# The mean of squares in linear attention by plain fp32 matmuls instead of a rounded part and a remainder

## The edit

The squares, `sq`, go to TensorE as they are, in plain fp32, and so does `head_mean`. ScalarE's second, rounded square, VectorE's subtraction (step O of its queue) and two semaphores fall away. S has two matmuls instead of four.

```diff
-    head_mean = at("head_mean", [P, P], F32R, c_at + 512)
+    head_mean = at("head_mean", [P, P], F32, c_at + 512)
...
                 elif step[0] == "S":          # TensorE
                     pe.wait_ge(o_copied, n + 1)
-                    pe.wait_ge(sq_ready, n + 1)
-                    for i, m in enumerate((use.sq_hi, use.sq_lo)):
-                        for o, tile in zip(banks, two(m[:, :])):
-                            mm = nc.tensor.matmul(o, head_mean[:, :], tile, start=(i == 0), stop=(i == 1))
+                    pe.wait_ge(sq_full, n + 1)
+                    for o, tile in zip(banks, two(use.sq[:, :])):
+                        mm = nc.tensor.matmul(o, head_mean[:, :], tile, start=True, stop=True)
                     mm.then_inc(ss_done, 1)
...
                     nc.scalar.activation(halves(sq[:, :]), u, ACT.Square).then_inc(sq_full, 1)
-                    nc.scalar.activation(halves(sq_hi[:, :]), u, ACT.Square).then_inc(sq_hi_ready, 1)
...
-                elif step[0] == "O":          # VectorE
-                    dve.wait_ge(sq_full, n + 1)
-                    dve.wait_ge(sq_hi_ready, n + 1)
-                    nc.vector.tensor_tensor(sq_lo[:, :], sq[:, :], sq_hi[:, :].bitcast(F32),
-                                            ALU.subtract).then_inc(sq_ready, 1)
...
-            for step in "T0 T1 W0 O0 O1 T2 G N0 T3 M0 N1 M1 O2 O3 W1 N2 M2 X0 N3 M3".split():
+            for step in "T0 T1 W0 T2 G N0 T3 M0 N1 M1 W1 N2 M2 X0 N3 M3".split():
...
                     if more:
-                        if n == 1:
-                            attention("O0", b + 1)
                         if n == 3:
                             attention("T2", b + 1)
-                        if n == 4:
-                            attention("O2", b + 1)
...
-                        if n == 2:
-                            attention("O1", b + 1)
...
-                        if n == 5:
-                            attention("O3", b + 1)
```

More of the change, by code:

```diff
@@ L244, in split_precision_mlp_kernel @@
         qT_done, qT_hi_ready, qT_ready = sem("qT_done"), sem("qT_hi_ready"), sem("qT_ready")
-        o_done, o_copied, sq_hi_ready = sem("o_done"), sem("o_copied"), sem("sq_hi_ready")
-        sq_full, sq_ready, ss_done = sem("sq_full"), sem("sq_ready"), sem("ss_done")
+        o_done, o_copied = sem("o_done"), sem("o_copied")
+        sq_full, ss_done = sem("sq_full"), sem("ss_done")
         ln_ready, rinv_ready, rsq_ready, ms_used = (sem(n) for n in ("ln_ready", "rinv_ready", "rsq_ready", "ms_used"))
@@ L934, in attention @@
                 t_ps, u = use.t_ps, use.u_ps[:, :, 0:HALF]
-                qT_hi, sq, sq_hi, rinv, nt = use.qT_hi, use.sq, use.sq_hi, use.rinv, use.nt
+                qT_hi, sq, rinv, nt = use.qT_hi, use.sq, use.rinv, use.nt
                 if step[0] == "T":
@@ L1322, in attention @@
                 t_ps, qT_hi, qT_lo = use.t_ps, use.qT_hi, use.qT_lo
-                sq, sq_hi, sq_lo, rinv, nt = use.sq, use.sq_hi, use.sq_lo, use.rinv, use.nt
+                rinv, nt = use.rinv, use.nt
                 if step[0] == "T":
@@ L1517, in split_y @@
                                         ALU.subtract).then_inc(y_ready, 1)
-            nc.vector.memset(head_mean[:, :].bitcast(F32), 0.0).then_inc(mean_zeroed, 1)
+            nc.vector.memset(head_mean[:, :], 0.0).then_inc(mean_zeroed, 1)
             nc.vector.memset(kv_hi[:, :, :].bitcast(F32), 0.0).then_inc(consts_ready, 1)
@@ L1526, in _ @@
                 s = slice(half * D, (half + 1) * D)
-                nc.vector.memset(head_mean[s, s].bitcast(F32), 1.0 / D).then_inc(consts_ready, 1)
+                nc.vector.memset(head_mean[s, s], 1.0 / D).then_inc(consts_ready, 1)
             dve.wait_ge(consts_ready, CONSTS)
-            for step in "T0 T1 W0 O0 O1 T2 G N0 T3 M0 N1 M1 O2 O3 W1 N2 M2 X0 N3 M3".split():
+            for step in "T0 T1 W0 T2 G N0 T3 M0 N1 M1 W1 N2 M2 X0 N3 M3".split():
                 if step[0] == "W":
```

## The program it belongs to

```python
def _attn_ref(q, k, v, g_norm):            # (8, 8, 576, 64)
    kv = np.einsum('bhsd,bhse->bhde', k, v)
    out = np.einsum('bhsd,bhde->bhse', q, kv)
    rms = np.sqrt(np.mean(out * out, axis=-1, keepdims=True) + 1e-06)
    return (out / rms * g_norm).astype(np.float32)

x = attn_out.transpose(0, 2, 1, 3).reshape(B * S, H * D)
h = np.maximum(np.maximum(x @ w1, x @ w2), x @ w3)      # 512 -> 768
x = h @ w_out                                           # 768 -> 512
h = x @ w_in                                            # 512 -> 2048
g = s * np.maximum(h, 0.0) ** 2 + b
out = g @ moe2_w_out                                    # 2048 -> 512
```

## Baseline

| | before |
|---|---|
| median of 3 runs | 1494.4 us (1494.17 to 1494.89) |
| the profiled execution | 1494.49 us, span 1492.4 us |
| TensorE matmul busy | 1418.2 us, 95% |
| VectorE busy | 966.1 us, 65% |
| ScalarE busy | 718.2 us, 48% |
| chain that ended last: TensorE | 85% |
| chain that ended last: VectorE | 8% |

### Its profile

The page is one execution under the profiler, slowest core; times in us unless marked ns, Lnnn a source line. Parts: engine busy times, 40 slices in busy tenths (PEclk is TensorE's granted clock), DMA queues, the critical chain, the costliest instruction groups (busy, mean ns, idle before and its releaser), DMA issues.

```text
span 1492.4 us, 23966 instructions
## 1 busy us (share of the span) xinstructions
PE 1418.2 (95%) x8676; PEld 1315.3 (88%) x8676; DVE 966.1 (65%) x1471; ACT 718.2 (48%) x1299; POOL 233.9 (16%) x175
## 2 busy tenths in 40 slices
PE   5589999999999999999799999999998999999999
PEld 5579999899999999999689898898987989898897
DVE  5976666666666668988865373654778465484752
ACT  4445554555555535555445363553655345262450
POOL 5910101010100141332700000000171000000000
PEclk9689999999999999999899999999999999999999
DMA  8222223133132044444301111010340312213111
GB/s 243 67 73 73 84 68 105 52 94 104 59 86 81 33 138 150 165 189 155 143 29 57 44 55 70 28 56 36 107 149 20 120 50 77 77 49 126 49 36 64
DMA packets 124826, 129.16 MB, mean 87 GB/s; under 512 B 52032, under 2 KB 88896, under 8 KB 124736
## 3 DMA queue, kind: packets, MB, share of 16 engines
q1 hardware_dynamic: 124736, 127.95, 26.3%
HBM read 85.46 MB, written 42.47 MB: 86 GB/s over the span
## 4 chain that ended last, share of the span: by engine, by line
PE 85%; DVE 8%; issue 2%; ACT 2%; POOL 2%; SPq 0%; DMA 0%; DVEq 0%; ACTq 0%
PE pair L628 30%; PE pair L811 22%; PE pair L891 9%; PE pair L890 9%; PE pair L889 9%; PE pair L620 2%; PE pair L656 1%; PE pair L651 1%; PE pair L669 1%; DVE block_sb L1734 1%; DVE first_nt L1347 1%; DVE h_lo L1454 1%; DVE first_qT_lo L1332 1%; ACT first_qT_hi L944 1%; POOL win_sum L521 1%
## 5 line engine op out<-in xcount | busy, mean ns | idle before, releaser
L628 PE MATMUL pair<-x_hi,w_hi 128*128 128x288 f32 x1008 | 307.7, 305 | 35.9 <-DVE c L1396 16.3
L628 PE MATMUL pair<-x_lo,w_hi 128*128 128x288 f32 x1008 | 301.0, 299 | 0.0
L628 PE MATMUL pair<-x_hi,w_lo 128*128 128x288 f32 x1008 | 300.0, 298 | 0.0
L811 PE MATMUL pair<-y_hi,win_hi 128*128 128x384 f32 x672 | 228.0, 339 | 13.8 <-ACT s_sb L1212 9.6
L628 PEld LDWEIGHTS pair<-x_hi,w_hi 128*128 128x128 f32 x1008 | 192.5, 191 | 43.7 <-DVE c L1396 21.6
L891 PE MATMUL pair<-wo_hi,g_lo 128*128 128x512 f32 x576 | 228.7, 397 | 0.0
L890 PE MATMUL pair<-wo_lo,g_hi 128*128 128x512 f32 x576 | 227.5, 395 | 0.0
L811 PE MATMUL pair<-y_hi,win_lo 128*128 128x384 f32 x672 | 227.4, 338 | 0.0
L811 PE MATMUL pair<-y_lo,win_hi 128*128 128x384 f32 x672 | 227.3, 338 | 0.0
L889 PE MATMUL pair<-wo_hi,g_hi 128*128 128x512 f32 x576 | 226.5, 393 | 0.0
L628 PEld LDWEIGHTS pair<-x_lo,w_hi 128*128 128x128 f32 x1008 | 193.2, 192 | 0.0
(11 more groups left out here) (150 smaller groups left out, 2224.2 us busy)
## 6 DMA issues: line engine op xcount, KB each, us to landing
y_raw<-y_scratch SPq DMA_DIRECT2D x12, 1536.0 KB, 6.8
h_scratch<-h_sb SPq DMA_DIRECT2D x24, 576.0 KB, 3.3
h_raw<-h_scratch SPq DMA_DIRECT2D x6, 2304.0 KB, 9.1
q_in<-in_q_dram SPq DMA_DIRECT2D x64, 144.0 KB, 2.6
y_scratch<-y_sb SPq DMA_DIRECT2D x12, 768.0 KB, 3.8
part_scratch<-out_sb SPq DMA_DIRECT2D x36, 256.0 KB, 2.0
out_sb<-part_scratch SPq DMA_DIRECT2D x36, 256.0 KB, 2.6
out_dram<-out_sb SPq DMA_DIRECT2D x36, 256.0 KB, 2.0
```

The costliest lines, as they stand in the source:

```text
L628: mm = nc.tensor.matmul(bank, w[:, kt, :], m[:, kt, :], start=start and kt == 0 and n == 0, stop=kt == kts - 1 and n == 2, skip_group_chec ...
L811: mm = nc.tensor.matmul(bank, wt[i][:, w, kt, :], mt[:, m, kt, :], start=start and kt == 0 and n == 0, stop=stop and kt == KH - 1 and n == ...
```

## Timing with the edit

The edit hardly moved the run time (+0.39%).

The changed kernel takes 1500.2 us (median of 13 runs, 1497.5 to 1503.0), the kernel before beside it 1494.2 us (13 runs): a ratio of 1.0039, 95% interval 1.003 to 1.0049, or 6.0 us. The forecast was 1504 us, in a range of 1496.5 to 1509.5.

What follows compares the result with a forecast made beforehand. The prediction took the whole loop over the eight batches to be bound by TensorE. Its sum was 1494.4 + 11.5 (plain matmuls) - 1.0 (waits in the loop) - 0.9 (start) = 1504 us, range 1496.5 to 1509.5.

Steps and rivals of the forecast that it cites:

- The price of a plain matmul: Sums of squares in the loop, on TensorE: 0.92 us a set instead of 0.52, 11.5 us more, bounds 5 and 18.
- The waits in the loop: TensorE's waits in the loop for VectorE's subtraction: their removal saves only 1.0 us.
- TensorE's larger wait: TensorE's 15.8 us wait in the loop for c, behind VectorE's normalization, which idled for ScalarE: freed time does not reach it.
- The start: Ahead of the loop: removing a 2.2 us subtraction from the chain, over half eaten by slower sums, saves 0.9 us.
- The way to the other side: Sums of squares on TensorE: plain records stream at the rounded pace, a set stays 0.52 us, only waits are saved: 1492.5 us.

## Review

### Why the prediction was right

The forecast was 1504 us, 9.6 us slower; the changed kernel took 1500.2 us, 6.0 us slower. The direction and its cause hold. Of the three terms, the price of the new matmuls was set a little too low, and both savings were set much too low. With the sizes that the runs showed, the sum is 12.7 - 3.7 - 2.9 = 6.1 us.

**The main cause.** The loop is bound by TensorE, and the sum of squares stands in its queue. Two plain fp32 matmuls of 128x288 keep it for 1.06 us, where the four rounded ones took 0.60 us: 0.46 us more in each of the 28 sets that the loop holds. With the plain matmuls alone, and the work of the other engines put back, a batch of four sets took 66.62 us instead of 64.84, and the kernel 1506.2 us instead of 1492.9. That is the loss; what falls away on the other engines is gain.

**The price of a plain matmul** was taken as the middle between two rates that the kernel's short plain matmuls of 64 columns show, 1.2 and 2.0 ns a column: 0.46 us for 288 columns, 0.4 us more a set, 11.5 us in all. Measured were four records at a distance of 0.24 us, so 0.48 us for a matmul, and 28 times 0.455 = 12.7 us. That is within 10%, but the middle was a guess between far bounds, and that it came so close was luck. At the granted clock of 1.00 of that stretch (2.4 GHz) 0.48 us is four cycles a column. The Trainium skill says in "FP8 and Floating Point Precision", TensorE Precision Notes, that true FP32 takes four passes through the array, high and low parts with each other. The trace agrees: 288 columns four times at 2.4 GHz make 0.48 us.

**The waits in the loop** were forecast to give back 1.0 us, the idle time that the view of waits put down to the subtraction. This is the first term that was mis-sized. With TensorE's work as before and only the subtraction and the second square gone, the sixth batch took 0.55 us less; and of the two kernels with plain sums, the one without the subtraction took 0.52 us less for it than the one that kept it (66.10 and 66.62 us). Over seven batches that makes 3.6 to 3.9 us, an estimate from one batch of each trace. The view counts idle time from the end of a matmul's record, which is 0.29 us long, but the next matmul could start 0.13 us after the start of the one before. A wait of up to 0.16 us is not seen at all, and the last set of a batch, shown with 0.16 us, came 0.32 us late. That TensorE's larger wait, for the tile `c` of VectorE, would not shrink was right: 0.74 us twice in an undisturbed batch, 0.75 after.

**The start** was forecast to come 0.9 us earlier. With the change made ahead of the loop alone, the loop's first product came 2.8 us earlier and the kernel was 2.9 us faster; in the trace of the whole change the product came 3.8 us earlier. This is the second mis-sized term. The prediction counted one subtraction of 2.2 us on the chain and let the slower sums, at half the clock, eat over half of it. The sums were that slow: 1.93 us a set on the chain instead of 1.31, at a granted clock of 0.50 from 28 to 34 us (1.2 GHz). But VectorE's queue held two subtractions in a row there, 31.96 to 35.31 us, ahead of a split of weights and the next normalization. Both went, 3.35 us, and part of the slower sums ran beside the split: VectorE then waited 1.17 us for ScalarE and began that normalization 2.6 us earlier. Most of the further 1.2 us up to the loop is a single VectorE operation that took 2.12 us in the one trace and 1.17 in the other, and is not shown to belong to the change.

**The way to the other side** was that both records of a plain matmul stream at the pace of the rounded ones. Their distance is 0.24 us against 0.13, so it didn't occur. Had it, the kernel would be faster: with TensorE's work as before and the other engines' work gone it took 1486.8 us, beside 1493.6 for the kernel before.

### What to carry to other kernels

Price a matmul by the distance between starts at the bottleneck engine, not by the count of instructions: here two plain fp32 matmuls replaced four rounded ones and took 1.06 us instead of 0.60. Freed work on other engines pays where they set the pace, so look for the stretches ahead of and between loops where another engine's queue is the chain, and take out of the sum all that stands in that queue, not the piece that the chain happens to name. When waits of a pipelined engine are added up, take them from the distance between starts too, since the idle time shown begins only at the record's end.

### What the runs showed of the hardware

The subtraction on VectorE, 0.75 us in most sets, took 2.22 us ahead of the loop, in the kernel before. Timeline of VectorE and GpSimd there:

```profile
31.49 2.09 POOL L528 CAST w_hi<-w_sum 128x1792 fp32r<-128x1792 f32 x1
...
31.96 2.22 DVE L1337 TENSOR_TENSOR first_sq_lo<-first_sq,first_sq_hi 128x576 fp32r<-128x576 f32 x1
...
33.54 1.23 POOL L515 TENSOR_TENSOR w_sum<-w_sum 128x256 f32<-128x256 f32 x1
...
34.11 1.28 DVE L1337 TENSOR_TENSOR second_sq_lo<-second_sq,second_sq_hi 128x576 fp32r<-128x576 f32 x1
...
35.31 2.55 DVE L1364 TENSOR_TENSOR w_lo<-w_sum,w_hi 128x1792 fp32r<-128x1792 f32 x1
```

Both subtractions end 0.6 us after the GpSimd instruction that was running when they started (33.58 and 34.77 us), a little less than the 0.75 us that one takes elsewhere, as if they had begun about then. The Trainium skill says in "SBUF — State Buffer", section "SBUF: two separate sides", that VectorE, in an operation with two SBUF inputs, and GpSimd, when it reads SBUF, lock a pair of ports from each other for a whole instruction. The rows agree with that; no run took GpSimd's work away to test it. If that is the cause, a VectorE operation that reads two SBUF tensors costs more ahead of the loop than its 0.75 us, and its removal is worth more there.

The plain matmuls of 64 columns alternate between two heads, whose results lie in different halves of the partitions. Two over the tail take 0.26 us, but the eight ahead of them take 0.61 us, 0.076 us each. At the four cycles a column that the 288 columns showed, 64 columns would need 0.107 us, an estimate, so the eight seem to overlap in part. That was not tested.
